# A linear-attention and two-layer MLP kernel: weight sums moved behind the next tile's scaling on GpSimd, finer buffer waits, and a reordered fill and change-over

### What does this kernel compute?

```python
def _attn_ref(q, k, v):                       # 4 x 8 x 768 x 64
    gamma = 1.0 - 2.0 ** (-5.0 - np.arange(H))
    for t in range(S):
        state = gamma * state + einsum('bhd,bhe->bhde', k[:, :, t], v[:, :, t])
        y[:, :, t] = scale * einsum('bhd,bhde->bhe', q[:, :, t], state)

def _moe_ref(x, w_in, w_out, g_ln):           # 3072 tokens, 512 -> 1024 -> 512
    h = x @ w_in
    e = np.exp(h - np.max(h, axis=-1, keepdims=True))
    solu = h * e / (np.sum(e, axis=-1, keepdims=True) + 1e-09)
    ln = (solu - mean(solu)) / np.sqrt(var(solu) + 1e-06) * g_ln
    return ln @ w_out

def _moe2_ref(x, w_in, w_out):                # 512 -> 2048 -> 512
    h = x @ w_in
    return (h * np.cos(h)) @ w_out
```

### What was edited?

In `STEP`, WS moves from the end of a step, with the step's own tile, to a place behind PK, PV and SG of the next one. ScalarE's X waits for the readers of the part of `xs` that it overwrites, and no longer for all of them. XS of the first pair is done by VectorE (XS0), and the order of the filling changes; the wait of L2a for all of WOL is split in three, and WOL and WOH have other places. The second building of `head` and `tail` goes, so the first one counts: the normalisation of the last tile (MO, EX, U) now stands in the step of the one before it. Two waits come with it, in EX and at the reciprocal. Part of the first building is shown beneath the diff.

```diff
--- before.py
+++ after.py
@@ -91,10 +91,10 @@
 FIRST_FILL = [[], [], [], [(LO, 0), (LO, 1)], [], [(LO, 2), (LO, 3)], [(LO, 4), (LO, 5)]]
 
 
-STEP = [("PK", 0), ("PV", 0), ("SG", 1), ("MO", 4), ("PA", 3), ("PC", 4), ("T0", 5), ("PB", 3),
+STEP = [("PK", 0), ("PV", 0), ("SG", 1), ("WS", 1), ("MO", 4), ("PA", 3), ("PC", 4), ("T0", 5), ("PB", 3),
         ("PD", 4), ("ME", 4), ("T1", 5), ("EX", 4), ("WH", 1), ("OS", 1), ("SC", 0), ("DL", 1),
         ("OP", 1), ("YT", 6), ("U", 4), ("CEN", 4), ("SM", 0), ("X", 1), ("WD", 1), ("WE", 1),
-        ("ST", 1), ("XE", 1), ("XS", 1), ("WS", 0), ("L2a", 5), ("SQ", 4), ("XH", 1), ("XI", 1),
+        ("ST", 1), ("XE", 1), ("XS", 1), ("L2a", 5), ("SQ", 4), ("XH", 1), ("XI", 1),
         ("L2b", 5), ("XL", 1), ("VAR", 4), ("XM", 1)]
 LAG = 6
 
@@ -272,26 +272,24 @@
             inside = n < TILES - 1 and (offset >= 0 or not isinstance(b, int) or b > 0)
             return offset if inside and n >= 0 else None
 
-        head, tail = [], []
-
 
         pe_first = [("Z", 11), ("SC", 0), ("Z", 4), ("OP", 0), ("DL", 0), ("Z", 2), ("SC", 1),
                     ("OS", 1), ("OP", 1), ("DL", 1), ("ZI", 6), ("PA1", 0), ("ZI", 8), ("PA2", 0),
                     ("SC", 2), ("OS", 2), ("DL", 2), ("OP", 2), ("PB1", 0), ("ZI", 4), ("PB2", 0),
                     ("SC", 3), ("ZI", 12)]
         act_first = [("X", 0), ("WVH", 0), ("X", 1), ("WVH", 1), ("WVH", 2), ("PA", 0), ("XH", 1),
-                     ("WVH", 3), ("XI", 1), ("X", 2), ("PB", 0), ("WVH", 4), ("WVH", 5),
+                     ("WVH", 3), ("XI", 1), ("WVH", 4), ("X", 2), ("PB", 0), ("WVH", 5),
                      ("WVH", 6), ("WOH", 0)]
         dve_first = [("QS", 0), ("ID", 0), ("SC0", 0), ("SC1", 0), ("QS", 1), ("ST", 0), ("XE", 0),
-                     ("SC0", 1), ("SC1", 1), ("TS", 0), ("WVL", 0), ("ST", 1), ("TS", 1),
-                     ("WVL", 1), ("WVL", 2), ("SC0", 2), ("SC1", 2), ("PA", 0), ("XL", 1),
-                     ("WVL", 3), ("ST", 2), ("TS", 2), ("XM", 1), ("WVL", 4), ("TS", 3),
-                     ("WVL", 5), ("WVL", 6), ("XE", 2), ("SC0", 3), ("SC1", 3)]
-        pool_first = [("NS", 0), ("NS", 1), ("SG", 1), ("XS", 1), ("QS", 2), ("NS", 2), ("SG", 2),
-                      ("QS", 3), ("NS", 3)]
+                     ("SC0", 1), ("SC1", 1), ("WVL", 0), ("TS", 0), ("ST", 1), ("XS0", 1),
+                     ("TS", 1), ("WVL", 1), ("QS", 2), ("WVL", 2), ("PA", 0), ("SC0", 2),
+                     ("SC1", 2), ("XL", 1), ("WVL", 3), ("TS", 2), ("ST", 2), ("XM", 1),
+                     ("WVL", 4), ("TS", 3), ("WVL", 5), ("WVL", 6)]
+        pool_first = [("NS", 0), ("NS", 1), ("SG", 1), ("NS", 2), ("SG", 2), ("QS", 3), ("NS", 3)]
         head, tail = [], []
-        outputs = {(4, "EX"): [("WOH", 1)], (4, "SQ"): [("WOH", 2), ("WOH", 3)],
-                   (4, "XL"): [("WOL", 0)], (5, "PB"): [("WOL", 1)], (5, "T1"): [("WOL", 2)],
+        outputs = {(4, "PC"): [("SC0", 3), ("SC1", 3)], (4, "PD"): [("XE", 2)],
+                   (4, "ME"): [("WOL", 0)], (4, "EX"): [("WOH", 1)], (4, "ST"): [("WOL", 1)],
+                   (5, "PA"): [("WOH", 2)], (5, "PB"): [("WOL", 2)], (5, "EX"): [("WOH", 3)],
                    (5, "CEN"): [("WOL", 3)]}
         for n in range(4, TILES):
             for name, behind in STEP:
@@ -318,56 +316,6 @@
         tail += [("T0", last), ("P", P5), ("YH", P7), ("YL", P7), ("P", P3), ("T1", last),
                  ("YH", P4), ("YL", P4), ("L2a", last), ("YT", last - 1), ("P", P7),
                  ("L2b", last), ("P", P4), ("Q", P1), ("YT", last), ("Q", P2)]
-
...
-        late = {(25, "YT"): [("TA", 0)],
-                (26, "EX"): [("YH", P1), ("YL", P1)], (26, "U"): [("YH", P2), ("YL", P2)],
-                (26, "CEN"): [("YH", P6), ("YL", P6)],
-                (27, "T0"): [("YH", P5), ("TBL", 0), ("P", P1), ("YL", P5), ("P", P2)],
-                (27, "T1"): [("YH", P3), ("YL", P3)],
-                (27, "YT"): [("P", P6)],
-                (27, "L2b"): [("YH", P7), ("YL", P7)],
-                (28, "T0"): [("P", P5), ("YH", P4), ("YL", P4), ("P", P3)],
-                (28, "YT"): [("P", P7)],
-                (28, "L2b"): [("P", P4), ("Q", P1)]}
-        for n in range(NT, NT + LAG):
-            for name, behind in STEP:
-                if n - behind < NT and name not in ("WE", "WS", "WH", "WD"):
-                    tail.append((name, n - behind))
-                tail += late.get((n, name), [])
-        tail += [("Q", P2)]
 
         def wait(eng, s, batch, tile, per=1, i=0, per_batch=TILES):
 
@@ -757,12 +705,17 @@
                     if g == 0:
                         wait(pe, zl_done, b, t, 2, 0)
                         wait(pe, y_done, b, t - 1)
-                        if isinstance(b, int) and b * TILES + t == 0:
-                            pe.wait_ge(w1o_lo, K1 // 2)
+                        first = isinstance(b, int) and b * TILES + t == 0
+                        if first:
+                            pe.wait_ge(w1o_lo, 2)
                         second_half(range(4), True, False)
                         wait(pe, zl_done, b, t, 2, 1)
+                        if first:
+                            pe.wait_ge(w1o_lo, 3)
                         second_half(range(4, 6), False, False)
                     else:
+                        if isinstance(b, int) and b * TILES + t == 0:
+                            pe.wait_ge(w1o_lo, 4)
                         second_half(range(6, 8), False, True).then_inc(l2_done, 1)
                 elif name == "YT":
                     if isinstance(b, int) and t == NT - 1:
@@ -904,7 +857,11 @@
                 m = t // 2
                 if name == "X":
                     wait(act, o_done, b, t)
-                    pair_wait(act, xs_lo, b, m - 1, 2, 1)
+                    if par == 0:
+                        pair_wait(act, xs_done, b, m - 1, 4, 3)
+                        pair_wait(act, xa_lo, b, m - 1)
+                    else:
+                        pair_wait(act, xs_lo, b, m - 1, 2, 0)
                     act.copy(xs[:, 2 * par:2 * par + 2, :, :].rearrange("p a k t -> p (a k) t"),
                              ps_o).then_inc(x_done, 1)
                     if par == 0:
@@ -953,6 +910,8 @@
                     last.then_inc(w1o_hi, 1)
                 elif name == "EX":
                     wait(act, nm_done, b, t)
+                    if isinstance(b, int) and t == NT - 1:
+                        wait(act, sq1_done, b, t - 1)
                     act.activation(e_b, h_of[par], ACT.Exp,
                                    bias=nmax[:, par:par + 1],
                                    accum_out=esum[:, par:par + 1]).then_inc(e_done, 1)
@@ -1271,6 +1230,15 @@
                     dve.tensor_tensor(xv_l[:, 2:5, :, :], xs[:, XA22:XS2 + 1, :, :],
                                       xv_h[:, 2:5, :, :].bitcast(F32), ALU.subtract)\
                         .then_inc(xs_lo, 1)
+                elif name == "XS0":
+                    wait(dve, x_done, b, t)
+                    x = [xs[:, i, :, :] for i in range(8)]
+                    dve.tensor_tensor(x[XS1], x[XA21], x[XA22], ALU.add).then_inc(xs_done, 1)
+                    dve.wait_ge(xs_done, 1)
+                    dve.tensor_tensor(x[XS2], x[XS1], x[XA11], ALU.subtract).then_inc(xs_done, 1)
+                    dve.tensor_tensor(x[XS3], x[XA11], x[XA21], ALU.subtract).then_inc(xs_done, 1)
+                    dve.wait_ge(xs_done, 2)
+                    dve.tensor_tensor(x[XS4], x[XA12], x[XS2], ALU.subtract).then_inc(xs_done, 1)
                 elif name == "XM" and par == 1:
                     pair_wait(dve, xs_hi, b, m, 2, 1)
                     dve.tensor_tensor(xv_l[:, 5:7, :, :], xs[:, XS3:XS4 + 1, :, :],
@@ -1343,6 +1311,8 @@
                     dve.tensor_scalar(nmu[:, par:par + 1], usum[:, par:par + 1], -1.0 / FF1, None,
                                       ALU.mult).then_inc(nmu_done, 1)
                     wait(dve, es_done, b, t)
+                    if isinstance(b, int) and t == NT - 1:
+                        wait(dve, scl_done, b, t - 2, 2, 1)
                     dve.reciprocal(rinv[:, par:par + 1], esum1[:, par:par + 1])\
                         .then_inc(ri_done, 1)
                 elif name == "CEN":
```

### Where does the old version spend its time?

How to read it: one execution, slowest core, us unless ns; L and a number is a source line. 1 busy time by engine, 2 the same in 40 slices (tenths; PEclk the granted TensorE clock), 3 DMA queues, 4 the chain that set the end, 5 groups by cost and what they waited for, 6 DMA issues and landing times.

```text
span 924.4 us, 14922 instructions
## 1 busy us (share of the span) xinstructions
PE 879.3 (95%) x5206; PEld 769.9 (83%) x5206; DVE 616.5 (67%) x880; ACT 500.2 (54%) x776; POOL 183.7 (20%) x234
## 2 busy tenths in 40 slices
PE   8769999999999999888999999999999999999998
PEld 7557787887788888777999999999999999999997
DVE  6876687667876786575656676666765667755554
ACT  3363554555455555475646565545765556655553
POOL 4442355336433652410000000000000000000000
PEclk9999999999999999999999999999999999999999
DMA  9424457454746464083975446544446343454301
GB/s 341 152 76 165 160 174 253 150 192 154 244 151 213 148 229 160 15 271 103 380 223 159 121 113 191 182 125 113 124 146 222 112 125 113 125 182 125 114 0 68
DMA packets 106663, 148.18 MB, mean 160 GB/s; under 512 B 7424, under 2 KB 77184, under 8 KB 106624
## 3 DMA queue, kind: packets, MB, share of 16 engines
q1 hardware_dynamic: 106624, 147.69, 49.1%
HBM read 112.01 MB, written 35.65 MB: 160 GB/s over the span
## 4 chain that ended last, share of the span: by engine, by line
PE 76%; DVE 7%; issue 5%; POOL 4%; DMA 4%; ACT 3%; SPq 1%; DVEq 0%; POOLq 0%; ACTq 0%
PE bank L418 23%; PE bank L421 23%; PE bank L420 23%; DMA w_raw<-w_in 3%; PE bank L664 2%; PE bank L718 1%; POOL w_raw L1199 1%; PE bank L751 1%; POOL raw L1138 1%; DVE work L1338 1%; PE bank L774 1%; DVE p_m L1246 1%; PE bank L701 1%; PE bank L689 1%; ACT work L956 1%
## 5 line engine op out<-in xcount | busy, mean ns | idle before, releaser
L418 PE MATMUL bank<-yc_h,ring 128*128 128x384 f32 x448 | 151.6, 338 | 3.6 <-ACT c L1103 2.3
L420 PE MATMUL bank<-yc_l,ring 128*128 128x384 f32 x448 | 151.4, 338 | 0.0
L421 PE MATMUL bank<-yc_h,ring 128*128 128x384 f32 x448 | 151.0, 337 | 0.0
L1405 DVE SCALAR_TENSOR_TENSOR gg<-turns,c 128x768 f32<-128x768 int32 x64 | 61.0, 954 | 68.9 <-ACT turns L1017 68.9
L1017 ACT ACTIVATE turns<-c 128x768 int32<-128x768 f32 x64 | 54.2, 847 | 78.3 <-DVE c L1475 75.8
L1023 ACT ACTIVATE gg<-gg 128x768 f32<-128x768 f32 x64 | 54.2, 847 | 77.0 <-DVE gg L1412 76.9
L418 PEld LDWEIGHTS bank<-yc_h,ring 128*128 128x128 f32 x448 | 84.0, 188 | 12.3 <-issue 4.9
L420 PEld LDWEIGHTS bank<-yc_l,ring 128*128 128x128 f32 x448 | 84.2, 188 | 7.1
L421 PEld LDWEIGHTS bank<-yc_h,ring 128*128 128x128 f32 x448 | 84.0, 188 | 0.0
L1199 POOL TENSOR_TENSOR y_raw<-y_raw,t 128x768 f32<-128x768 f32 x4 | 7.9, 1963 | 369.6 <-DVE yc_l L1387 369.6
L418 PE MATMUL bank<-w1o_h,z_h 128*128 128x512 f32 x192 | 77.6, 404 | 3.7 <-DVE w1o_l L1323 3.7
(11 more groups left out here) (128 smaller groups left out, 1893.3 us busy)
## 6 DMA issues: line engine op xcount, KB each, us to landing
ring<-w_split SPq DMA_DIRECT2D x224, 256.0 KB, 2.8
w_split<-w_out SPq DMA_DIRECT2D x16, 896.0 KB, 5.4
w2o_split<-wo_out SPq DMA_DIRECT2D x16, 512.0 KB, 6.2
w2o<-w2o_split SPq DMA_DIRECT2D x8, 1024.0 KB, 7.8
raw<-qT SPq DMA_DIRECT2D x24, 256.0 KB, 3.1
raw<-kT SPq DMA_DIRECT2D x24, 256.0 KB, 2.7
raw<-kn SPq DMA_DIRECT2D x24, 256.0 KB, 3.8
raw<-vn SPq DMA_DIRECT2D x24, 256.0 KB, 4.6
```

The lines of the kernel that those rows point to most:

```text
L418: eng.matmul(dst, ah, bh, start=first and i == 0, stop=False, skip_group_check=read_between)
L420: eng.matmul(dst, ah, bl, start=False, stop=False, skip_group_check=read_between)
L421: m = eng.matmul(dst, al, bh, start=False, stop=last_one and i == n - 1, skip_group_check=read_between)
L1405: dve.scalar_tensor_tensor(gg[:, r, :], turns[:, r, :], -TWO_PI_HI, flat(c_32[:, r, :, :]), ALU.mult, ALU.add)\
```

### How fast was the old version?

| | |
|---|---|
| time, median of 3 runs | 931.5 us |
| time of the profiled execution | 926.21 us |
| its span | 924.4 us |
| TensorE matmul, busy | 879.3 us, 95% |
| VectorE, busy | 616.5 us, 67% |
| ScalarE, busy | 500.2 us, 54% |
| GpSimd, busy | 183.7 us, 20% |
| DMA | 148.18 MB, 160 GB/s over the span |

### What did the forecast say?

The prediction took TensorE to set the time, its own work unchanged and its waits to be won: 9 us in steady steps, 4 in the filling and 2 at the change of halves, 15 us, so 916.5, stated as 917 us; range 909 to 926.

### What happened to the run time?

Faster: a run takes 3.1% less time than it did.

The changed kernel takes 902.7 us (median of 4 runs, 902.02 to 905.07) against 931.7 us for the kernel before beside it (930.67 to 934.24): ratio 0.969, 95% interval 0.966 to 0.972, 29 us less. The forecast was 917 us with a range of 909 to 926, so the direction held and the gain was twice the 14.5 us that it meant. The profiled execution took 905.07 us at a span of 903.1 us, 21 us less than the span before.

What follows compares the result with a forecast made beforehand.

Steps and rivals of the forecast that it cites:

- Steady steps: 90 to 360 us: scaling of q no longer depends on the weight load; 9 of TensorE's 10.5 us of waits won.
- The 1.5 us kept back: Steady steps: 1.5 of the 10.5 us left for ScalarE's waits in WH, which come closer behind the sums.
- Filling: 40 to 80 us: splitting the WOL wait and loosening X's wins 3.7 us and some slow matmuls; counted as 4 us.
- the finer wait: Filling: loosening ScalarE's 10.1 us wait for X's old condition helps the gain; no size of its own.
- a burden: Filling: VectorE, busy 15.65 of 20 us, gets four more sums, set against the gain; no size of its own.
- Change of halves: 360 to 460 us: last tile's maximum, exp and sum move ahead, so its transposes come sooner; counted as 2 us.
- The way to the other side: Late sums delay X and exp about 1 us in 18 steps, fuller VectorE lists cost 2 us: 937 us; slower 0.05.

Runs made afterwards that it cites:

- five kernels with the ring intact: Kernels other than the kernel before with the old place of WS and SyncE's old order, one profiled execution each: 271.9, 272.1, 275.1, 268.1 and 270.4 us from tile 6 to 23.
- the 275.1 us execution: Profiled execution of the kernel before with only the change of halves altered (other tail and its two waits); timed at 930.0 us against 933.5, ratio 0.997.

### Why was the prediction right in its direction and half of the size?

The forecast was 14.5 us less, the measured change 29 us less. The main cause of the 29 us: GpSimd scales q for the next tile, and TensorE's scores wait for it; in the old order GpSimd first stood waiting for a load of weights (102.4 us in 16 waits), because the four sums of those weights (WS) came ahead of the scaling. With the sums moved behind the scaling, and nothing else changed, the kernel took 913.3 us against 933.5 beside it. With the sums put back in the changed kernel it took 916.3 against 902.7. So that one move is worth 14 to 20 us; the filling 8 to 10, the change of halves 3.5 to 4.3, and the finer waits of ScalarE's copy X nothing that can be told from zero.

- **What bounds the kernel.** The forecast said TensorE, its own work unchanged and its waits to be won. Right: its busy time went from 879.3 to 880.9 us while the span fell by 21 us.
- **Steady steps, forecast 9 us: the step that failed most.** It took the 10.5 us of TensorE's waits in one trace as the price of the load's wait, and even kept 1.5 back for ScalarE. The mechanism was right, the size was not; measured, the move is worth 13.6 us (sums put back) to 20.2 us (sums moved alone). Three things were missed. First, that wait closes a ring and its length changes from one execution to the next: the load is issued after the scores of its step, lands 4.4 to 6.4 us later, is summed, and only then the next q is scaled for the next scores. Over 17 steps, from the scores of tile 6 to those of tile 23, the kernel before took 266.8 us in its profiled execution, and five kernels with the ring intact took 268.1 to 275.1 us; every kernel without a wait for the scaling took 255.7. The mean of the five is 15.8 us above that, where the trace that the forecast read had 11.1. A sign of it was known beforehand: that profiled execution took 926.2 us, the median 931.5. Second, the matmuls behind a wait can run at the lower clock: in the 275.1 us execution 14.3 us were waits, and the other 5 us of the 19.4 lost were matmuls such as the scores that took 2.08 instead of 1.16 us. Third, the moved sums also help ahead of the steady steps: with them alone the scores of tile 6 began at 80.6 instead of 84.3 us. The 1.5 us kept back was not needed: ScalarE's copy of the weights did not hold TensorE up once in the changed kernel's steady steps.
- **That it is the load, and not the sums' 1.84 us.** With the sums left ahead of the scaling, but their load issued sooner (WD, VectorE's difference that frees the buffer of the load, moved ahead of two other pieces of its work, and SyncE's weight transfers ahead of its other loads), the stretch also took 255.7 us, and the kernel 917.0 against 929.5. Moving WD alone did nothing that can be told from zero (931.6 against 934.8), since SyncE's queue then held the load back by 3.3 us in the step read. The Trainium skill, DMA: Bandwidth & Descriptors, says under Rules for kernel authors to issue a transfer early and to wait for its semaphore late; by these runs either half is enough here, and the change did the second.
- **Filling, forecast 4 us, measured 7.9 to 10.0.** The term was mis-sized. It counted one wait of 3.7 us of TensorE for the last WOL (VectorE's making of the low parts of the second weights) and little more, though TensorE idled 13.3 us from 40 to 80 us; after the change it idled 3.6. Putting back only the places of WOL and WOH (the high parts, made by ScalarE) and the single wait took 6.2 us, so that this is the part that pays. Why it pays more than the wait is in part argued: with the old places the wait itself came back as only 2.1 us, the work of WOL also stands ahead of the last steps of tile 1 on VectorE, and slow matmuls followed the wait in the kernel before (eight took 0.59 to 0.63 us, where the next ones took 0.39 or 0.40). The 1.7 us between 6.2 and 7.9, and the overlap with the moved sums, were not split further.
- **ScalarE's copy X waited 10.1 us for all readers of its buffer; the forecast counted the finer wait as part of the gain of the filling.** No run bears it out: with the finer wait alone, 931.3 against 933.5 with an interval that holds no change; with the old wait put back, 901.0 against 902.7. ScalarE was not on the path there. The first pair's sums on VectorE, which the forecast counted as a burden, were none either: 902.3 us with them back on GpSimd.
- **Change of halves, forecast 2 us, measured 3.5 to 4.3.** The mechanism was right (the last tile's normalisation beside that of the tile before it); it is worth 3.3 us in the two traces (86.3 against 83.0 us from the scores of tile 23 to ScalarE's third rounding of the second half). The 2 us were not worked out from a row, so the size was a guess.
- **The way to the other side**, ScalarE held up by later sums: it did not come. The sums ended 0.7 and 0.8 us before ScalarE's copy of them (WH) in the two steps read, and TensorE had no wait at all from 90 to 360 us.

### What carries over to other kernels?

A wait for a load that stands ahead of small work for the critical engine can close a ring: the load is issued behind that engine's work and lets the next piece of it go. Look for both cuts, the small work ahead of the wait or the load ahead in its queue, and follow the load back through the issuing queue and not only to the instruction that frees its buffer. Price such a wait from more than one execution, since 17 steps with a ring over a transfer took 267 to 275 us where the same work without it took 255.7 each time; and treat a long wait of an engine off the path (10.1 us of ScalarE here) as worth nothing until the critical engine is seen waiting for it.

### What did the runs show of the hardware?

The load of 256 KB into `w_raw` landed 5.9 us (median of 15) after its issue when four 256 KB loads, a store of y and the store of the finished weights went out ahead of it, and 4.3 us when only the store of the finished weights did.

VectorE and GpSimd took longer when both worked at once on two operands in SBUF. Rows of VectorE and of GpSimd in the changed kernel's filling:

```profile
21.53 2.06 DVE L1284 TENSOR_TENSOR w1i_l<-w_raw,w1i_h 128x1024 fp32r<-128x1024 f32 x1
...
24.96 1.21 DVE L1284 TENSOR_TENSOR w1i_l<-work,w1i_h 128x1024 fp32r<-128x1024 f32 x1
```

```profile
14.31 1.04 POOL L1113 TENSOR_TENSOR s<-s,cst 128x512 f32<-128x512 f32 x1
20.87 1.65 POOL L1102 TENSOR_TENSOR raw<-raw,cst 128x512 f32<-128x512 f32 x1 [5.51 <-DMA raw<-vn]
22.48 2.02 POOL L1113 TENSOR_TENSOR s<-s,cst 128x512 f32<-128x512 f32 x1
```

A difference of the same shape took 2.06 us on VectorE beside GpSimd's work and 1.21 us without it, and the same product took GpSimd 2.02 us beside it and 1.04 us alone. The Trainium skill, GPSIMD Engine Reference, Specifications, says that GpSimd shares its ways into SBUF with VectorE and contends with instructions of two SBUF inputs; these rows agree.

A wait of one length was not always followed by the same clock. In the changed kernel a wait of 3.2 us (51.3 to 54.5 us) was followed by twelve 128x512 matmuls of 0.63 to 0.80 us (granted clock 0.73 from 55 to 65 us); with ScalarE's X waiting again for all readers of its buffer, the same wait of 3.2 us was followed by ones of 0.39 to 0.50 us (granted clock 1.00 from 55 to 65 us). The Trainium skill, TensorE: Matmul & The Clock Gate, Part 1, says of a kernel's start that the number of slow matmuls varies between runs of the same kernel. The timed runs of the changed kernel agree: its mean granted clock was 0.991 in the run of 905.07 us and 0.997 in that of 902.02. In the filling such a difference is worth some 3 us: the scores of tile 6 began at 75.8 us in the changed kernel and at 72.8 us with the old waits of X and the full clock.
